# Transposing the activations of a channel mix with TensorE instead of VectorE

### What does this kernel compute?

```python
X = np.fft.fft(np.fft.fft(x, axis=1), axis=2).real          # x: (4, 3072, 256)
x = moe_ref(X.reshape(12288, 256), ...)                      # top-1 of 8 experts, 256 -> 1024 -> 256
x = x.reshape(4, 3072, 256)

def _moe2_ref(x, mu_k, mu_r, w_k, w_v, w_r):
    x_prev = np.concatenate([np.zeros((B, 1, D)), x[:, :-1, :]], axis=1)
    xk = mu_k * x + (1.0 - mu_k) * x_prev
    xr = mu_r * x + (1.0 - mu_r) * x_prev
    k = np.maximum(xk @ w_k, 0.0)
    v = k * k @ w_v
    r = 1.0 / (1.0 + np.exp(-(xr @ w_r)))
    return (r * v).astype(np.float32)
```

### Which lines change?

The tile is loaded with whole rows on the partitions in one transfer, TensorE transposes it (eight 128x128 transposes into PSUM banks 0 and 1, issued for tile t+1 between the key and gate matmuls of tile t), and ScalarE and VectorE each copy one bank to `xc`. The order of the channels is then the natural one, so the reordering of the weights goes.

```diff
-Q = 32
-BLOCKS = np.arange(D).reshape(P // Q, D // P, Q).transpose(1, 0, 2).reshape(D)
...
-        xm = [part(f"xm{n}", [TC // Q, DC, Q]) for n in range(2)]
+        xm = [part(f"xm{n}", [J, D]) for n in range(2)]
...
-        TILE_IN = 16 * (2 * P // Q)
...
             def load_c(t, s):
                 r0 = t * TC + t // (S // TC)
-                stripes = [(slice(a * Q, (a + 1) * Q), slice(a * DC * Q, (a + 1) * DC * Q)) for a in range(P // Q)]
-                for lanes, cols in stripes:
-                    sp.dma_start(xm[s][lanes].rearrange("i t c f -> i t (c f)"),
-                                 moe_flat[bass.ds(r0 + 1, TC), cols].rearrange("(t i) f -> i t f", i=Q)
-                                 ).then_inc(c_in[s], 16)
-                for lanes, cols in stripes:
-                    sp.dma_start(xc[s][lanes, :, 0:1], moe_flat[bass.ds(r0, 1), cols].rearrange("o (c q) -> q c o", q=Q),
-                                 allow_slow_non_contiguous=True).then_inc(c_in[s], 16)
+                sp.dma_start(xm[s][:], moe_flat[bass.ds(r0 + 1, TC), :].rearrange("(j p) c -> p j c", j=J)
+                             ).then_inc(c_in[s], 16)
+                sp.dma_start(xc[s][:, :, 0:1], moe_flat[bass.ds(r0, 1), :].rearrange("o (c p) -> p c o", p=P),
+                             allow_slow_non_contiguous=True).then_inc(c_in[s], 16)
...
+            def tile_t(t, s):
+                pe.wait_ge(c_in[s], 32 * (t // 2 + 1))
+                wait(pe, c_xa, t)
+                wait(pe, c_xv, t)
+                for c in range(DC):
+                    for j in range(J):
+                        last = tp(ps[:, c, j * P:(j + 1) * P], xm[s][:, j, c * P:(c + 1) * P], ident[:])
+                last.then_inc(c_tr, 1)
...
                     last.then_inc(c_k, 1)
+                if not isinstance(t, int) or t + 1 < NT:
+                    tile_t(t + 1, 1 - s)
                 pe.wait_ge(c_xs, t * 2 + 2)
...
+            tile_t(0, 0)
             for t in range(2):
                 c_step(t, t)
...
             def tile_a(t, s):
+                act.wait_ge(c_tr, t + 1)
+                copy(xc[s][:, 0, 1:TC + 1], ps[:, 0, :]).then_inc(c_xa, 1)
+                act.wait_ge(c_xa, t + 1)
+                act.wait_ge(c_xv, t + 1)
                 wait(act, c_mix, t * 4)
                 for m_ in range(2):
                     for c in range(DC):
-                        if m_ == 0:
-                            act.wait_ge(c_xv, t * DC + (c + 1))
...
             def tile_v(t, s):
-                dve.wait_ge(c_in[s], (t // 2 + 1) * TILE_IN)
-                for c in range(DC):
-                    v.transpose(xc[s][:, c, 1:TC + 1], xm[s][:, :, c, :]).then_inc(c_xv, 1)
+                dve.wait_ge(c_tr, t + 1)
+                copy(xc[s][:, 1, 1:TC + 1], ps[:, 1, :]).then_inc(c_xv, 1)
...
-"mu_k": c(moe2_mu_k[BLOCKS].reshape(DC, P).T), "mu_r": c(moe2_mu_r[BLOCKS].reshape(DC, P).T),
-        "w_k": c(moe2_w_k[BLOCKS]), "w_v": c(moe2_w_v), "w_r": c(moe2_w_r[BLOCKS]),
+"mu_k": c(moe2_mu_k.reshape(DC, P).T), "mu_r": c(moe2_mu_r.reshape(DC, P).T),
+        "w_k": c(moe2_w_k), "w_v": c(moe2_w_v), "w_r": c(moe2_w_r),
```

More of the change, by code:

```diff
@@ L337, in fft_moe_channel_mix @@
         c_in = [sem(f"c_in{n}") for n in range(2)]
+        c_tr = sem("c_tr")
         c_omm = sem("c_omm")
+        c_xa = sem("c_xa")
         c_xv = sem("c_xv")
@@ L1300 @@
             moe_w1[:, ORDER, :].reshape(E, DC, P, F).transpose(0, 2, 1, 3).reshape(E, P, DC * F),
-            moe_w2.reshape(E, FC, P, D).transpose(0, 2, 1, 3).reshape(E, P, FC * D)], 2)), "mu_k": c(moe2_mu_k[BLOCKS].reshape(DC, P).T), "mu_r": c(moe2_mu_r[BLOCKS].reshape(DC, P).T),
-        "w_k": c(moe2_w_k[BLOCKS]), "w_v": c(moe2_w_v), "w_r": c(moe2_w_r[BLOCKS]),
+            moe_w2.reshape(E, FC, P, D).transpose(0, 2, 1, 3).reshape(E, P, FC * D)], 2)), "mu_k": c(moe2_mu_k.reshape(DC, P).T), "mu_r": c(moe2_mu_r.reshape(DC, P).T),
+        "w_k": c(moe2_w_k), "w_v": c(moe2_w_v), "w_r": c(moe2_w_r),
     }
```

### What did one profiled run look like?

The page is one execution under the profiler, slowest core; times in us unless marked ns, Lnnn a source line. Parts: engine busy times, 40 slices in busy tenths (PEclk is TensorE's granted clock), DMA queues, the critical chain, the costliest instruction groups (busy, mean ns, idle before and its releaser), DMA issues.

```text
span 1506.7 us, 29572 instructions
## 1 busy us (share of the span) xinstructions
PE 1452.6 (96%) x10702; PEld 1382.5 (92%) x10702; DVE 1021.9 (68%) x1789; ACT 874.1 (58%) x1682; POOL 250.7 (17%) x225
## 2 busy tenths in 40 slices
PE   6998889999999999999999969999999999999998
PEld 6887789999999999999999959998989898999998
DVE  4777776766666666666666656767676777767674
ACT  1664475666666666665666555656565655656563
POOL 2146436732311111111111100000000000000000
PEclk9999999999999999999999989999999999999999
DMA  8225357887656666556666222112121212121200
GB/s 242 72 86 153 109 191 237 291 289 291 225 210 213 211 233 225 218 205 215 222 222 236 81 42 51 35 37 47 28 56 28 56 28 56 28 56 28 54 16 29
DMA packets 103508, 201.48 MB, mean 134 GB/s; under 512 B 65702, under 2 KB 79893, under 8 KB 94744
## 3 DMA queue, kind: packets, MB, share of 16 engines
q1 hardware_dynamic: 93560, 175.43, 36.9%
q0 software_dynamic: 9888, 25.28, 4.6%
HBM read 160.44 MB, written 42.06 MB: 134 GB/s over the span
## 4 chain that ended last, share of the span: by engine, by line
PE 73%; DVE 17%; ACT 3%; issue 3%; DMA 2%; SPq 1%; POOL 1%; DVEq 0%; POOLq 0%; ACTq 0%
PE ps L576 62%; DVE k_split L1195 8%; DVE k2f L1202 6%; PE ps L602 4%; PE ps L636 3%; PE ps L584 1%; PE ps L625 1%; PE ps L626 1%; ACT relu L889 1%; ACT k_split L883 1%; DMA we_raw<-w_e 1%; POOL rows L1245 1%; DVE we L1066 0%; SPq L488 0%; DMA tau_b<-tau 0%
## 5 line engine op out<-in xcount | busy, mean ns | idle before, releaser
L576 PE MATMUL ps<-we,ht 128*128 128x256 f32 x2640 | 330.5, 284 | 2.1 <-DVE ht L1136 2.1
L576 PE MATMUL ps<-xgt,we 128*128 128x256 f32 x2640 | 324.3, 282 | 4.6 <-DVE we L1066 3.8
L576 PEld LDWEIGHTS ps<-xgt,we 128*128 128x128 f32 x2640 | 318.9, 190 | 5.3 <-issue 4.2
L576 PEld LDWEIGHTS ps<-we,ht 128*128 128x128 f32 x2640 | 319.8, 188 | 3.0 <-DVE ht L1136 2.7
L576 PE MATMUL ps<-w_split,k_split 128*128 128x256 f32 x2304 | 282.6, 284 | 3.9 <-DVE k_split L1195 3.8
L576 PEld LDWEIGHTS ps<-w_split,k_split 128*128 128x128 f32 x2304 | 277.7, 192 | 8.8 <-DVE k_split L1195 8.8
L576 PE MATMUL ps<-x_split,w_split 128*128 128x512 f32 x1152 | 267.7, 392 | 13.0 <-DVE x_split L1189 13.0
L1136 DVE SCALAR_TENSOR_TENSOR ht<-ps,ht 128x512 fp32r<-128x512 f32 x220 | 146.5, 686 | 193.0 <-ACT ht L819 192.9
L1066 DVE TENSOR_TENSOR we<-we_raw,we 128x1024 fp32r<-128x1024 f32 x220 | 263.7, 1220 | 17.5 <-ACT we L761 17.5
L576 PEld LDWEIGHTS ps<-x_split,w_split 128*128 128x128 f32 x1152 | 216.1, 189 | 57.3 <-issue 13.2
L761 ACT CAST we<-we_raw 128x1024 fp32r<-128x1024 f32 x220 | 226.4, 1057 | 4.0 <-DMA we_raw<-w_e 4.0
(11 more groups left out here) (131 smaller groups left out, 1231.4 us busy)
## 6 DMA issues: line engine op xcount, KB each, us to landing
we_raw<-w_e SPq DMA_DIRECT2D x55, 2048.0 KB, 8.4
xg<-rows SPq DMA_DIRECT2D x55, 258.0 KB, 2.7
xin<-x SPq DMA_DIRECT2D x16, 768.0 KB, 6.0
xm<-moe SPq DMA_DIRECT2D x96, 128.0 KB, 3.3
out<-yc SPq DMA_DIRECT2D x24, 512.0 KB, 3.3
rows<-tailc SPq DMA_DIRECT2D x9, 258.0 KB, 3.1
moe<-yo,ids POOLq DMA_INDIRECT x110
f<-c_f SPq DMA_DIRECT2D x1, 1664.0 KB, 16.8
```

Of the source, the lines that this page charges most:

```text
L576: ins = mm(o, a(i), b_(k), start=first_ and n == 0, stop=last_ and n == 2)
```

### What were the times without the change?

| | |
|---|---|
| time | 1508.25 us (1505.44 to 1508.89, 3 runs) |
| profiled execution | 1508.89 us, span 1506.7 us |
| granted TensorE clock, mean | 0.988 |
| TensorE matmul busy | 1452.6 us (96%) |
| VectorE busy | 1021.9 us (68%) |
| ScalarE busy | 874.1 us (58%) |
| `xc<-xm` transposes, one | 0.69 us on VectorE |

### Faster or slower?

The kernel now needs 0.76% more time.

| | before | after |
|---|---|---|
| time | 1508.57 us (1505.44 to 1509.78, 4 runs) | 1518.01 us (1515.67 to 1519.12, 4 runs) |
| ratio after / before | | 1.0076, 95% interval 1.0053 to 1.0099 |
| span of the profiled execution | 1506.7 us | 1518.4 us |
| TensorE matmul busy | 1452.6 us | 1470.5 us |
| VectorE busy | 1021.9 us | 1006.2 us |

The change costs 9.4 us by the medians of the table, which are of four executions each, and 11.7 us between the two profiled executions; both lie within the interval of 8 to 15 us. The ratio 1.0076 in the table is not that of these two medians, which is 1.0063; more executions than these four are on record. All twelve of the changed kernel have a median of 1518.86 us (1515.67 to 1524.72), and 19 of the kernel before one of 1507.47 us. By these the change costs 11.4 us, a ratio of 1.0076. VectorE does 15.7 us less, and it buys nothing.

What follows compares the result with a forecast made beforehand. TensorE was taken to set the pace of the last 24 tiles, bar one short wait per tile. 1508.25 us plus 10.1 (23 tiles x 0.44) less 0.3 at the entry gave 1518 us, range 1512.5 to 1522.5.

Steps and rivals of the forecast that it cites:

- What bounds: Last 24 tiles: TensorE sets the pace with one short exception per tile; VectorE has slack behind its release; period 25.72 us.
- The price of a transpose: Between key and gate matmuls: 90 ns each, from four that hold back the next matmuls 0.36 us; eight cost 0.72 us.
- The way to the other side: Eight transposes in 0.45 us minus 0.37 us wait leave 2 us, loads return 2.5: 1507.8 us; faster 0.04, within 0.2% 0.10.
- What is filled: Ahead of the value matmuls: 0.28 us of the transposes fill the wait for VectorE's last k_split, 0.44 us per tile stay.
- The evictions: Copies of the transposes, one on ScalarE and one on VectorE, run under the value matmuls and are free.
- The entry: First tile's start: sooner loads against added transposes and eviction, counted as nothing to 1 us gained, 0.3 in the sum.
- The loads: At the entry, two larger transfers instead of eight should be there about 2 us sooner.
- The transposes and the copy: At the entry, eight transposes on an idle TensorE and an eviction come before the mixing, about 1.5 to 2 us.
- The sum: Whole kernel: 1508.25 + 10.1 for 23 tiles - 0.3 for the entry = 1518 us.

### Why was the prediction right?

The prediction was 1518 us, and 1518.01 us were measured (1518.86 us over all twelve executions on record). Point by point:

- **What bounds.** It said that TensorE sets the pace of the 24 tiles, and that VectorE has slack. Right, and this is the main cause of the outcome: the change moves work from an engine with slack to the one that sets the time. Eight spare transposes per tile added to the kernel before, with VectorE's left in place, took 1519.56 us, as much as the change; the changed kernel with its transposes left out took 1507.81 us beside 1507.47 us. Larger loads (64339 DMA packets instead of 103508), copies from PSUM and 15.7 us less VectorE work are worth nothing in the tiles, since TensorE waited for none of them.
- **The price of a transpose.** It took 90 ns from a row of four in the expert layer, by how long they hold back the next matmul, so 0.72 us for eight. This term was too small. Transposes start 109 ns apart in rows of 4, 8 and 16 alike, and eight cost 0.87 us: the matmul that follows a row of them starts early, 28 ns behind the last, and the one behind it starts late by as much. Per-instruction durations (about 272 ns) would have given over 2 us: it is the distance between starts that is paid. The way to the other side had eight in 0.45 us, 56 ns each, which is about a quarter of the 227 ns between the key matmuls of 512 columns; no row of transposes in the runs shows it: at the full clock they start 109 ns apart in every one.
- **What is filled.** It read a wait of 0.28 us per tile ahead of the value matmuls (its own 121 ns per matmul gives 0.30) and set it against the transposes. This term was too small as well. With 4, 8 and 16 spare transposes per tile 0.42, 0.42 and 0.41 us were filled: a wait of 0.32 us, and 0.10 us by which the value matmuls run quicker once they are not released late. The two errors, 0.15 and 0.14 us, cancel, which was luck: the difference of 0.44 us stands beside a measured 26.18 - 25.72 = 0.46 us. Over the 23 tiles, from the first tile's end of key work to the start of the last gate matmuls, the traces have 602.27 us against 591.43: 10.84 us, where 10.1 was forecast.
- **The evictions.** They were called free. Right: with the transposes left out and the copies kept (0.58 us on ScalarE and 0.68 us on VectorE for each tile), the period is 25.72 us. The mixing that they feed ends 5.1 us ahead of the key matmuls that need it, and ended 4.7 us ahead before the change.
- **The entry.** This term had the wrong sign: it was put at nothing to 1 us gained (0.3 in the sum), and the traces show about 1.4 us lost. Two steps failed. The loads, put at about 2 us sooner, gave 1.2 us. The transposes and the copy, put at 1.5 to 2 us, took 1.95 us more than before until the mixing began, and the first key matmul came 0.6 us later. And the first key matmuls then ran at the lower clock for longer, 13.66 us instead of 12.89, a cost that the prediction left out. With eight spare transposes on the idle engine but off the mixing path that stretch took 13.93 us.
- **The sum.** By the two traces 10.8 + 1.4 = 12.2 us, less 0.5 us by which the expert layer happened to end sooner, is the 11.7 us between the spans, where 9.8 us were forecast. The medians of four differ by 9.4 us, those of all executions by 11.4 us, and the interval is about 8 to 15 us; that the forecast meets the first median to 0.01 us is luck within that interval.

### What carries over to other kernels?

Before moving work between engines, find the engine whose starts follow each other without a bracket. Here 15.7 us taken from VectorE were worth nothing, and of the 0.87 us per tile put on TensorE all but 0.42 us was paid, what the one short wait could take in. Measure that wait from the end of the work ahead of it at its own pace, not from the matmuls' idle bracket alone: here that bracket says 0.17 us, the one of the weight loads 0.37 us, the pace 0.32 us, and 0.42 us could be filled. Price a row of like instructions by the distance between its own starts (109 ns here), not by when the next group starts (90 ns each for four, 99 for eight). A transpose of 32x32 blocks, with the loads dealing the channels in stripes and the weights reordered to match, does the whole job here on an engine with slack.

### What did the runs show of the hardware?

- Transposes of 128x128 fp32 start 109 ns apart at the full clock, in rows of 4, 8 and 16 alike, and 213 ns apart at the lower one. The next matmul starts 28 ns behind the last of them and the one behind that 0.20 us later instead of 0.11 to 0.12, so how long a row holds back the next group (0.36, 0.79, 1.67 us) is some 0.08 us less than it costs.
- Eight transposes on the idle TensorE, begun 4.3 to 6.4 us ahead of the first key matmul, went with a later return of the clock: 5.4 to 6.2 us into the key stretch in three traces, against about 3 to 4 us in the five traces without them. It stood at 0.50 for about 17.1 us in the three and 13.6 us in the five. The cause was not tried.
- The idle bracket of the value matmuls understated what the late release cost. They had a bracket of 0.17 us; they started 0.32 us behind their pace, and the second one lost another 0.10 us.
